# The first tile of experts 0 and 1 taken ahead of each expert layer's tables, with a third weight buffer

## The diff under test

Two tiles, the first of expert 0 and of expert 1, are no longer part of the loops that the table bounds. GpSimd loads their rows (`early_tiles`) from the bins as they stand: in layer 0 before the last two groups of tokens are scattered, in layer 1 before the last three tiles of layer 0 are. These rows are zeroed at the start, so that a row without a token is known, and `taken` counts those that hold one; the table then starts behind them. TensorE does the tile of expert 0 and that of expert 1 before it waits for the table; in layer 0 the first product of tile 0 is spread over the last steps of attention, and in layer 1 the last ranks and the counts stand in the middle of tile 0's second product. The k and v tiles of attention become one tensor, which serves the expert layers as a third weight buffer.

```diff
+    EARLY = 2
+    LATE = 3
+    TILES = 40 + EARLY
+    BUFS = 3
+        kv = sb("kv", [P, 3, TPB, DM])
+        k_in, v_own, v_win = [kv[:, m, :, :] for m in range(3)]
+        w1_bufs = [w1_sb[:, 0:W_COLS], w1_sb[:, W_COLS:2 * W_COLS], kv_flat[:, 0:W_COLS]]
+        w2_bufs = [w2_sb[:, 0:W_COLS], w2_sb[:, W_COLS:2 * W_COLS], kv_flat[:, W_COLS:2 * W_COLS]]
...
+        def early_tiles(pool, n):
+            for e, rows in enumerate((x_g, x_g1)):
+                pool.dma_start(rows[:, :], bins[n][e * CAP:e * CAP + P, :]).then_inc(x_tile[n], 16)
+            pool.wait_ge(x_tile[n], 32)
...
# GpSimd, end of attention
                     landed(pool, 1, b)
+                early_tiles(pool, 0)
                 for g in range(2):
                     scatter_group(pool, hold_pool, 2 * B - 2 + g, g)
...
# GpSimd, layer 0
-                with pool.Fori(0, G) as i:
-                    bin_row(i) if n == 0 else out_row(i)
                 if n == 0:
+                    with pool.Fori(0, split) as i:
+                        bin_row(i)
+                    pool.wait_ge(L.xt, split + (LATE + FIRST))
+                    hold_pool()
+                    early_tiles(pool, 1)
+                    pool.sem_inc(L.x_ld, 32)
+                    for m in range(LATE):
+                        bin_row(split + m)
                     pool.sem_inc(x_binned, 1)
...
# VectorE
+            def early_valid(n):
+                dve.wait_ge(x_tile[n], 32)
+                id_col = DM + (2 * E if n == 0 else E + 1)
+                for e, rows in enumerate((x_g, x_g1)):
+                    ins = V.tensor_scalar(taken[:, e:e + 1], rows[:, id_col:id_col + 1], 0.0, None, ALU.is_gt)
+                ins.then_inc(s_taken, 1)
...
-                link(V.tensor_tensor(c, total, first_row, ALU.subtract))
+                link(V.tensor_tensor(low, banks[7][:, E:2 * E], first_row, ALU.add))
+                link(V.tensor_tensor(c, total, low, ALU.subtract))
...
# ScalarE, weights
-                    at = n * E + e + 2
+                    at = n * E + e + BUFS
...
# TensorE
+            def after_step(u):
+                if u == SUPER:
+                    pe.wait_ge(k_done, since(TPB * B))
+                    first_x()
+                if u == SUPER + 1:
+                    pe.wait_ge(scored, ALL_SCORED)
+                    early_product((0,))
+                if u == SUPER + 3:
+                    early_product((1, 2))
...
-                L.credit(pe, "pe")
-                pe.wait_ge(L.table, 1)
+                if n == 0:
+                    pe.wait_ge(s_hot, NT // GROUP)
+                    pe.wait_ge(s_pos, NT // GROUP + FIRST)
+                    counts([g_pre[:, GROUP, :]])
+                    w1, w2 = weights_here(0)
+                    x_tr(L, 1, x_g1, banks[6])
+                    second_full(L, 0, w2)
+                    pe.wait_ge(L.xt, 2 + FIRST)
+                    rank_rows(L, 0)
+                else:
+                    pe.sem_inc(L.t1, 1)
+                    w1, w2 = weights_here(E)
+                    first_full(L, 0, w1)
+                    pe.wait_ge(x_tile[1], 32)
+                    x_tr(L, 1, x_g1, banks[5])
+                    pe.wait_ge(layers[0].y, end + FIRST)
+                    def last_ranks():
+                        rank_rows(layers[0], end)
+                        counts([pre1[:, :], hot1[:, :]])
+                    second_full(L, 0, w2, last_ranks)
+                w1, w2 = weights_here(n * E + 1)
+                first_full(L, 1, w1)
+                second_full(L, 1, w2, lambda: next_x(L, 2))
+                if n == 0:
+                    rank_rows(L, 1)
+                pe.wait_ge(L.table, 1)
```

More of the change, by code:

```diff
@@ L142, in attention_moe_moe @@
         dot = sb("dot", [P, E])
-        dot_out = [v_win[:, e, :] if e < TPB else k_in[:, e - TPB, :] for e in range(E)]
+        spare = [buf[:, c, :, :].rearrange("p a t -> p (a t)") for buf in (q_t, k_t, neg_s) for c in range(2)]
+        dot_out = [x[:, at:at + DM] for x in spare for at in range(0, x.shape[1], DM)]
+        assert len(dot_out) == E
         tau_c = sb("tau_c", [P, 2])
@@ L149, in attention_moe_moe @@
         w2_sb = sb("w2_sb", [P, 2 * FC * DM])
+        kv_flat = kv[:, :, :, :].rearrange("p m j d -> p (m j d)")
+        W_COLS = KC * FF
+        assert FC * DM == W_COLS
+        w1_bufs = [w1_sb[:, 0:W_COLS], w1_sb[:, W_COLS:2 * W_COLS], kv_flat[:, 0:W_COLS]]
+        w2_bufs = [w2_sb[:, 0:W_COLS], w2_sb[:, W_COLS:2 * W_COLS], kv_flat[:, W_COLS:2 * W_COLS]]
         x_g = sb("x_g", [P, ROW])
+        x_g1 = sb("x_g1", [P, ROW])
+        taken = sb("taken", [P, E])
         x_gt = sb("x_gt", [P, KC, P])
@@ L224, in attention_moe_moe @@
         s_inv = sem("s_inv")
-        w1_ld = [[sem(f"w1_ld{l}{p}") for p in range(2)] for l in range(2)]
-        w2_ld = [[sem(f"w2_ld{l}{p}") for p in range(2)] for l in range(2)]
+        w1_ld = [sem(f"w1_ld{m}") for m in range(BUFS)]
+        w2_ld = [sem(f"w2_ld{m}") for m in range(BUFS)]
+        x_tile = [sem("x_tile0"), sem("x_tile1")]
+        s_taken = sem("s_taken")
         FIRST = 1
@@ L235, in attention_moe_moe @@
             "pool": [win_done, x_free, s_held],
-            "sp": vw_ld + [w1_ld[n][1] for n in range(2)] + [w2_ld[n][1] for n in range(2)],
+            "sp": vw_ld,
         }
@@ L241, in credit @@
                 eng.sem_inc(s, FIRST)
+            layers[0].credit(eng, name)
+            if name != "pool":
+                layers[1].credit(eng, name)
         def flat(buf):
@@ L423, in general_pool @@
         def general_pool(pool, hold_pool):
-            with pool.Fori(0, NT // GROUP) as t:
+            with pool.Fori(0, NT // GROUP - 2) as t:
+                scatter_group(pool, hold_pool, t, 0)
+                landed(pool, 0, t + 1)
+            early_tiles(pool, 0)
+            for t in range(NT // GROUP - 2, NT // GROUP):
                 scatter_group(pool, hold_pool, t, 0)
@@ L544, in tile_count @@
         def tile_count(eng, n):
-            return entry(eng, n, END, E - 1, 2 * E, TILES)
+            return entry(eng, n, END, E - 1, EARLY + 2 * E, TILES)
         def expert_spans(eng, n):
-            start = 0
+            start = EARLY
             for e in range(E):
-                mid = entry(eng, n, MID, e, 2 * e + 1, TILES)
-                end = entry(eng, n, END, e, 2 * e + 2, TILES)
+                mid = entry(eng, n, MID, e, EARLY + 2 * e + 1, TILES)
+                end = entry(eng, n, END, e, EARLY + 2 * e + 2, TILES)
                 yield e, start, mid, end
@@ L581, in attention_steps @@
                 step(B - 1, u)
+                if after is not None:
+                    after(u)
+        ALL_SCORED = FIRST + 2 * STEPS * B
         def window_v(j):
@@ L594, in attention_moe_moe, with load_w, load_w2, rows_of @@
         block = ctx.enter_context(nc.Block())
[L597 to L606, removed]
+        def load_w(eng, at):
+            eng.dma_start(w1_bufs[at % BUFS].rearrange("p (c f) -> p c f", c=KC),
+                          W1[at // E][at % E].rearrange("(c p) f -> p c f", p=P)).then_inc(w1_ld[at % BUFS], 16)
+        def load_w2(eng, at):
+            eng.dma_start(w2_bufs[at % BUFS].rearrange("p (c d) -> p c d", c=FC),
+                          W2[at // E][at % E].rearrange("(c p) d -> p c d", p=P)).then_inc(w2_ld[at % BUFS], 16)
+        def early_tiles(pool, n):
+            for e, rows in enumerate((x_g, x_g1)):
+                pool.dma_start(rows[:, :], bins[n][e * CAP:e * CAP + P, :]).then_inc(x_tile[n], 16)
+            pool.wait_ge(x_tile[n], 32)
+        def rows_of(i):
+            return 32 * (i - EARLY) + 32
         def fill_bin(eng, n, e, landed_sem):
@@ L655, in _ @@
                             window_v_copy(b, j)
+                for at in range(2):
+                    load_w(sp, at)
+                    load_w2(sp, at)
+                sp.wait_ge(pv_done, FIRST + STEPS * B)
+                sp.wait_ge(k_ps, FIRST + NT)
             with sp.Else():
                 general_loads(sp)
-            for e in range(2):
-                load_w(sp, 0, e)
-                load_w2(sp, 0, e)
+                for at in range(2):
+                    load_w(sp, at)
+                    load_w2(sp, at)
+            load_w(sp, 2)
+            load_w2(sp, 2)
             for n, L in enumerate(layers):
@@ L766, in _ @@
             for n, L in enumerate(layers):
-                L.credit(pool, "pool")
+                if n == 1:
+                    L.credit(pool, "pool")
                 pool.wait_ge(L.table, 1)
@@ L799, in out_row @@
                     pool.sem_inc(L.yc, 1)
-                with pool.Fori(0, G) as i:
-                    bin_row(i) if n == 0 else out_row(i)
                 if n == 0:
+                    with pool.Fori(0, split) as i:
[6 more added lines that the diff above has]
+                        bin_row(split + m)
                     pool.sem_inc(x_binned, 1)
+                else:
```

(140 more changed lines are left out.)

134 lines of the change are left out of this document (56 added, 78 removed).

## The program it belongs to

```python
# layer 0
e_idx = np.argmax(x @ w_gate, axis=1)
for e in range(E):
    mask = e_idx == e
    h = np.maximum(x[mask] @ w1[e], 0.0)          # 512 -> 1024
    out[mask] = gate_w[mask, None] * eom[mask, e, None] * (h @ w2[e])
# layer 1: the same form; the logits come from the normalised output of layer 0
logits = xn @ en.T / tau
out[mask] = gate_w[mask, None] * (np.maximum(x[mask] @ w1[e], 0) @ w2[e])
```

## The kernel as it stood

| | before |
|---|---|
| device time, median of 3 runs | 1121.52 us (1118.85 to 1124.13) |
| the profiled execution | 1119.41 us, span 1117.8 us |
| TensorE matmul busy | 1023.8 us (92%) |
| TensorE matmul busy in 235 to 245 us | 0.00 of 10 us |
| TensorE matmul busy in 695 to 715 us | 2.16 of 20 us |
| mean granted clock of TensorE | 0.96 |

### Profiler output for the unedited kernel

The page is one execution under the profiler, slowest core; times in us unless marked ns, Lnnn a source line. Parts: engine busy times, 40 slices in busy tenths (PEclk is TensorE's granted clock), DMA queues, the critical chain, the costliest instruction groups (busy, mean ns, idle before and its releaser), DMA issues.

```text
span 1117.8 us, 24722 instructions
## 1 busy us (share of the span) xinstructions
PE 1023.8 (92%) x6870; PEld 736.4 (66%) x6870; DVE 599.9 (54%) x2637; ACT 347.9 (31%) x1130; POOL 193.2 (17%) x385
## 2 busy tenths in 40 slices
PE   4999999939999999999999997499999999999994
PEld 3888888827667666765766664476666675676772
DVE  6788888833565676567656567333434233333321
ACT  3766767622222222123222222012212122122111
POOL 1122222220212121122111212111111011111111
PEclk8999999969999999999999998699999999999997
DMA  9855658351151515151515151514435152451010
GB/s 186 166 144 147 155 144 266 151 187 28 40 184 31 189 40 177 32 190 40 179 38 184 30 190 59 182 38 160 144 117 189 38 193 54 171 191 41 33 36 22
DMA packets 123416, 133.75 MB, mean 120 GB/s; under 512 B 82252, under 2 KB 82252, under 8 KB 123216
## 3 DMA queue, kind: packets, MB, share of 16 engines
q1 hardware_dynamic: 91904, 50.23, 18.1%
q10 hardware_dynamic: 24096, 62.22, 16.1%
q0 software_dynamic: 7344, 20.47, 4.9%
HBM read 105.82 MB, written 25.83 MB: 118 GB/s over the span
## 4 chain that ended last, share of the span: by engine, by line
PE 54%; issue 25%; DMA 11%; POOL 5%; DVE 3%; POOLq 1%; ACT 1%; DVEq 0%; ACTq 0%; SPq 0%
PE bank L1418 14%; PE bank L1428 13%; DMA bins<-q_in,sidx 10%; PE bank L1292 9%; PE bank L1334 4%; PE bank L1373 4%; PE bank L1460 4%; PE bank L1439 4%; POOL q_in L777 3%; POOL pad_p L725 2%; PE bank L1308 2%; ACT h_t L916 0%; DMA n_words<-in_n_local_dram 0%; POOLq L801 0%; DMA x_g<-bins 0%
## 5 line engine op out<-in xcount | busy, mean ns | idle before, releaser
L1418 PEld LDWEIGHTS bank<-x_gt,w_sb 128*128 128x128 f32 x2624 | 311.1, 199 | 23.5 <-issue 20.6
L1418 PE MATMUL bank<-x_gt,w_sb 128*128 128x128 f32 x2624 | 316.3, 284 | 10.7 <-issue 8.6
L1428 PE MATMUL bank<-w_sb,h_t 128*128 128x512 f32 x656 | 288.3, 592 | 0.0
L1428 PEld LDWEIGHTS bank<-w_sb,h_t 128*128 128x128 f32 x656 | 121.4, 190 | 137.3 <-issue 137.3
L725 POOL TENSOR_TENSOR pad_p<-zeros 128x1 f32<-128x1 f32 x158 | 37.6, 238 | 855.1 <-DVE y_two L1211 269.7
L903 ACT ACTIVATE h_t<-bank 128x256 f32<-128x256 f32 x164 | 62.3, 382 | 283.0 <-PE bank L1418 272.7
L1234 DVE CUSTOM_DVE_ANT_0 v_win<-y_two,nbias 128x512 f32<-128x512 f32 x192 | 120.4, 689 | 1.4
L1460 PE MATMUL bank<-w_sb,h_t 128*64 128x512 f32 x352 | 80.4, 598 | 7.3 <-ACT h_t L916 7.3
L1206 DVE CAST sidx<-r 128x1 int32<-128x1 f32 x31 | 4.8, 154 | 150.7 <-PE bank L1428 118.1
L940 ACT ACTIVATE y_two<-y_two 128x512 f32<-128x512 f32 x32 | 20.2, 632 | 195.9 <-DVE y_two L1211 165.5
L1439 PE MATMUL bank<-w_sb,x_gt 128*64 128x256 f32 x704 | 80.7, 382 | 0.0
(11 more groups left out here) (192 smaller groups left out, 1267.7 us busy)
## 6 DMA issues: line engine op xcount, KB each, us to landing
w_sb<-in_moe_w_dram ACTq DMA_DIRECT2D x28, 2048.0 KB, 11.9
x_g<-bins SPq DMA_DIRECT2D x130, 133.0 KB, 2.7
w_sb<-in_moe_w_dram SPq DMA_DIRECT2D x4, 2048.0 KB, 15.8
q_in<-in_q_dram SPq DMA_DIRECT2D x24, 256.0 KB, 4.0
k_in<-in_k_dram SPq DMA_DIRECT2D x24, 256.0 KB, 5.0
v_own<-in_v_dram SPq DMA_DIRECT2D x24, 256.0 KB, 3.5
v_win<-v_own SPq DMA_DIRECT2D x20, 192.0 KB, 3.7
nbias<-in_moe_expert_emb_dram ACTq DMA_DIRECT2D x1, 2048.0 KB, 9.3
```

What stands on the lines that cost most here:

```text
L1418: m_ = T.matmul(banks[k][:, f * P:(f + 1) * P], w1_sb[:, w1 + c * FF + at:w1 + c * FF + at + P], x_gt[:, c, :], start=(c == 0), stop=(c == ...
L1428: m_ = T.matmul(banks[4][:, :], h_t[:, c, :], w2_sb[:, w2 + c * DM:w2 + (c + 1) * DM], start=(c == 0), stop=(c == FC - 1))
```

## Measured

The edit saved 2.4% of the run time.

| | before | changed |
|---|---|---|
| device time, median | 1122.83 us (1118.85 to 1125.09, 4 runs) | 1095.58 us (1093.14 to 1098.55, 4 runs) |
| ratio to before, 95% interval | | 0.9757 [0.9726, 0.9788] |
| span of the profiled execution | 1117.8 us | 1093.6 us |
| TensorE matmul busy | 1023.8 us (92%) | 1028.2 us (94%) |
| mean granted clock | 0.96 | 0.98 |

The change is faster by 27.3 us in the medians and by 24.2 us between the two profiled executions; the rest of this text accounts for the 24.2. These are windows of the changed kernel at the two boundaries; the columns are those of the earlier trace rows.

A forecast was written before the change was run, and what follows sets the result against it. TensorE was taken to bound the kernel inside both expert layers, and a serial path of ranks, counts, table, fills and load at the two boundaries. 1121.5 - 19 - 20 + 7 gave about 1089 us, range 1077 to 1104.

The forecast's parts named there:

- That the early tiles fit into the holes, and the serial path goes on beneath them: Both boundaries: two full tiles offer 29 us of matmuls to each hole, more than its 17.4 or 22.8 us idle.
- The way in which it could have ended slower: Early tiles loaded too late on GpSimd's queue hold back its last scatters; holes stay, 1137 us; chance of slower 0.03.
- 19 us back at the first boundary: Between attention and layer 0: 19 us regained from 17.4 us idle and 3 us of slow clock.
- 20 us back at the second boundary: Between layers 0 and 1: 20 us regained of 22.8 idle; tile 1's second product waits for VectorE's table and scaling.
- 7 us for one more half tile by rounding: Expert 1 of layer 1: 128 tokens taken early still leave one full and one half tile, costing 7 us.
- That the third weight buffer takes nothing from the path: Expert layers' weights: no weight wait bounds the path now, so the third buffer was put at no gain.

## Afterwards

### Why the prediction was right in its sum and off in two of its terms

The main cause of the measured outcome: two full tiles for each expert layer, 29 us of matmuls, are done while the serial path from the last routed token to the table and the first loaded rows goes on. With TensorE held until each table was ready, and all else of the change kept, the kernel took 1118.79 us (ratio 0.9984 [0.9967, 1.0002]): the gain of 27 us was gone, and holes of 11.9 us before layer 0 and 16.9 us before layer 1 had reopened. The forecast was 1089 us within 1077 to 1104; 1095.58 us was measured.

Point by point:

**That the early tiles fit into the holes, and the serial path goes on beneath them: right.** TensorE's idle time at the boundaries fell from 17.4 to 3.9 us and from 22.8 to 6.7 us. The way in which it could have ended slower, early loads that hold back the last scatters and leave the holes open, did not come.

**19 us back at the first boundary: mis-sized, 12.4 us measured.** Three things took the rest, 8.5 us together. That is more than the 6.6 missing, as the change also filled idle time just ahead of the stretch that the forecast counted: 2.1 us in 225 to 230 us, of which 0.4 is left. The window of before (busy time of TensorE, its weight loads, VectorE, ScalarE, GpSimd, then clock, DMA share, GB/s):

```profile
225.00:230.00 5.00, 2.92 (x32) 2.52 (x31) 3.50 (x10) 0.00 (x0) 1.23 (x2) 1.00 0.97 322
```

- TensorE stands for 3.91 us after attention, before layer 0's counts. Every signal the counts wait for was there: VectorE's timeline has the last of them, the validity flags and the group's rows, at

```profile
231.10 0.20 DVE L1218 TENSOR_SCALAR taken<-x_g 128x1 f32<-128x1 f32 x2
...
237.21 0.17 DVE L512 CAST sc_i<-g_min 128x3 int32<-128x3 f32 x1
```

  and the counts start at 242.53. The transfer of expert 2's weights into the new third buffer was then filling the DMA engines (share 1.00 and 1.01 from 235 to 245 us). With that transfer asked for 14.6 us later the wait was 1.45 us, with the third buffer left out 1.51 us: it is the transfer that makes it long. What it holds back is most likely TensorE's next code, since attention's part of the program ends there; the profile calls the wait "issue", and an instruction queue's packet of 16 KB does fall into 236 to 240 us. That link is argued and not shown. The Trainium skill ("DMA: Bandwidth & Descriptors", Queues, rings and completion order) puts the refill rings on the same 16 engines as the data rings, and by that the delay under a full load would be expected; the trace agrees so far as the two shorter waits go.
- The clock fell to 0.50 in that hole, and the product behind it took 9.00 us and not 7.03: 2.0 us. With the hole at 1.45 or 1.51 us it took 7.03.
- Attention itself came to its end 2.6 us late (its last set of eight transposes at 224.11 against 221.54). The zeroing of rows, two DMA issues ahead of attention before, is now six between ScalarE's exponentials in the first batch. ScalarE's timeline has the last two of them, and then the exponentials that waited; TensorE's has its wait for what follows them:

```profile
31.33 2.62 ACTq L930 DMA_DIRECT2D bins<-none  x2
34.05 0.51 ACT L900 ACTIVATE probs<-neg_s,neg_m 128x256 f32<-128x256 f32 x1 [3.53 <-issue]
...
36.75 1.94 PE L1418 MATMUL bank<-ident,probs 128*128 128x128 f32 x8 [2.21 <-ACT y_two L909]
```

  One step of attention takes 8.2 us there (33.41 to 41.59), where the same step took 4.4 us before (36.05 to 40.41). The changed kernel starts its first scores 1.9 us sooner and stood 2.6 us ahead before this step, so it leaves it 1.2 us behind; the other 1.4 us gather slowly over the rest of attention, for which no row shows a cause. In the traces of four more kernels, equal up to there, the step took 6.0, 6.1, 6.3 and 10.5 us, and attention ended between 0.4 and 6.5 us later than before. With 10.5 us TensorE had waited 3.15 us; there as here the granted clock was 0.50 behind the wait, and in the three short ones, with waits of 1.6 to 1.9 us, it was not. The cost of the zeroing is read from the traces and was not tried by itself.

**20 us back at the second boundary: mis-sized, 14.9 us measured.** The forecast named VectorE's table and scaling as the limit, for TensorE's second product of tile 1; that wait is there, 2.62 us. It overlooked the hole ahead of tile 0, 3.70 us, with 2.6 us of slow clock in the product behind it. The rows of tile 0 had been copied at 672.7 us, but the signal stood in ScalarE's order behind the last squares and two weight issues. With TensorE waiting for the original signal instead, the hole was gone, the product took 7.41 us, and the stretch from layer 0's last product to layer 1's third tile fell from 41.9 to 34.1 us. 1.7 us of that difference lay in the product behind the short wait (6.26 us, where three other kernels took 4.56 behind the same wait).

**7 us for one more half tile by rounding: right, 5.8 us measured.** The changed kernel has 42 full and 21 half tiles where 41 and 22 were: a full tile of 14.45 us stands for a half tile of 8.6.

**That the third weight buffer takes nothing from the path: wrong, though no wait for weights was there to be shortened.** With two buffers the kernel took 1090.77 us (ratio 0.9725 [0.9688, 0.9762]) and no tile of the expert layers waited for weights, so the buffer wins nothing. But its first transfer is not free, as above; it lengthened the wait before the counts by 2.4 us and slowed the product behind by 2.0 us.

**One thing helped that was not forecast:** 3.2 us inside layer 0, where the clock fell at three changes of expert and not at six. For the forecast this is luck: other kernels with the same change showed three, four, four and six.

So 19 + 20 - 7 = 32 us were forecast, and 12.4 + 14.9 + 3.2 - 6.3 = 24.2 us stand in the profiled pair. The mechanism, the places and the price of rounding were right. What was missing were the new, smaller waits that the change makes at its own seams, and one of them comes from the third buffer, which was put at nothing.

### What to carry to other kernels

Work that fills a hole must be started by the signal that makes it possible, not by one passed on by an engine that has other things to do first: a hole of 3.7 us cost 6.3 with the clock. When a serial path is the limit, do a fixed and safe part of the next stage ahead of it, and count what the split does to the rounding of every group. Look at what a large prefetch meets: here it lengthened a wait of TensorE at one place and a small load at another. And check by leaving it out whether the buffer it fills is needed at all.

### What the runs showed of the hardware that was not expected

- Over the changed kernel and those made from it, a wait of 3.7 to 3.9 us let TensorE's clock fall to 0.50, and the next product was 2.0 to 3.0 us longer; behind waits of 1.45 and 1.51 us at the same place it was not. In attention the clock fell behind waits of 2.21 and 3.15 us and stayed up behind 1.6 to 1.9. Behind the waits of 2.57 to 2.62 us for the scaling of tile 0 it fell in one kernel of four. But at changes of expert, waits of 1.2 us were followed by a full-speed product of 7.41 us in some cases and by one of 9.03 or 9.04 us in others, in the same trace. The length of the last wait alone does not tell which.
- Small transfers that met a weight transfer of 4 MB landed late. The load of one tile's rows, 133 KB for each half, landed in a median of 2.7 us over the changed kernel; where it met the moved weight transfer (DMA share 1.00 to 1.05 from 250 to 260 us) it took 8.0 us. In the same 20 us the row fills of 133 KB that ScalarE and GpSimd issued took 7.5 and 7.1 us, against 2.6 and 3.0 in the changed kernel, so it was not only SyncE's own queue that was slow.
- DMA issues between ScalarE's activations cost a varying time. Behind six of them TensorE waited between 1.6 and 3.2 us in five traces, and one step of attention took 6.0 to 10.5 us where it had taken 4.4.
